# Which engine issues which of a pair's sixteen block moves in a sparse attention kernel

**Profile.** The page is one execution under the profiler, slowest core; times in us unless marked ns, Lnnn a source line. Parts: engine busy times, 40 slices in busy tenths (PEclk is TensorE's granted clock), DMA queues, the critical chain, the costliest instruction groups (busy, mean ns, idle before and its releaser), DMA issues.

```text
span 998.7 us, 18146 instructions
## 1 busy us (share of the span) xinstructions
PE 958.6 (96%) x6592; PEld 854.7 (86%) x6592; DVE 647.2 (65%) x1628; ACT 415.8 (42%) x984; POOL 500.6 (50%) x592
## 2 busy tenths in 40 slices
PE   5989979999999999999999999999999999999998
PEld 3545558778787878888999999999999999999998
DVE  5989899889998989813333333323857647557544
ACT  4667577666766666524323232323312203102110
POOL 2668788676767657505434242433634515326312
PEclk9999999999999999999999999999999999999999
DMA  7589897858686877567272222222310200200001
GB/s 265 169 253 307 234 281 195 251 160 246 184 256 180 244 198 204 156 192 285 72 263 96 95 65 87 88 95 95 107 51 1 96 1 12 85 1 30 20 1 48
DMA packets 54648, 141.57 MB, mean 142 GB/s; under 512 B 8480, under 2 KB 23840, under 8 KB 52768
## 3 DMA queue, kind: packets, MB, share of 16 engines
q1 hardware_dynamic: 43568, 107.97, 34.3%
q10 hardware_dynamic: 10992, 32.45, 11.5%
HBM read 72.23 MB, written 25.69 MB: 98 GB/s over the span
## 4 chain that ended last, share of the span: by engine, by line
PE 72%; DVE 11%; DMA 8%; issue 3%; SPq 2%; ACT 2%; POOL 1%; ACTq 1%; POOLq 0%
PE psum L919 18%; PE psum L879 12%; PE psum L864 11%; PE psum L931 10%; PE psum L823 10%; PE psum L785 6%; PE psum L766 4%; DMA zbuf<-ybuf 4%; DVE nmx L1200 3%; DVE e_ring L1213 3%; DMA yp<-g_raw 2%; SPq L588 2%; DVE g_raw L1246 1%; DMA k_raw<-k 1%; PE psum L837 1%
## 5 line engine op out<-in xcount | busy, mean ns | idle before, releaser
L1424 POOL TENSOR_TENSOR g<-g_raw,g 128x288 fp32r<-128x288 f32 x160 | 133.6, 847 | 226.6 <-ACT g L1069 210.3
L1453 POOL TENSOR_SCALAR e_ring<-e_ring,rden,uni 128x576 f32<-128x576 f32 x144 | 119.3, 828 | 61.0 <-DVE rden L1224 53.4
L1022 ACT ACTIVATE e_ring<-psum,nmx 128x576 f32<-128x576 f32 x144 | 106.8, 742 | 74.1 <-DVE nmx L1200 73.7
L766 PE MATMUL psum<-ks,qs 128*128 128x288 f32 x640 | 125.9, 323 | 10.7 <-DVE qs L1189 8.8
L1065 ACT ACTIVATE g_raw<-psum 128x288 f32<-128x288 f32 x128 | 52.7, 412 | 178.4 <-PE psum L864 158.7
L766 PEld LDWEIGHTS psum<-ks,qs 128*128 128x128 f32 x640 | 95.7, 191 | 35.6 <-issue 28.8
L1200 DVE TENSOR_REDUCE nmx<-psum 128x1 f32<-128x576 f32 x144 | 108.6, 754 | 23.5 <-PE psum L766 22.8
L1246 DVE SCALAR_TENSOR_TENSOR g_raw<-g_raw,beta_sb,psum 128x288 f32<-128x288 f32 x128 | 64.9, 510 | 83.6 <-ACT g_raw L1065 83.2
L1213 DVE SCALAR_TENSOR_TENSOR e_ring<-psum,thr,e_ring 128x576 f32<-128x576 f32 x144 | 114.9, 798 | 3.3 <-ACT e_ring L1022 3.1
L785 PE MATMUL psum<-zbuf,vs 128*64 128x320 f32 (+1 forms) x640 | 105.7, 426 | 9.4 <-DMA zbuf<-ybuf 9.4
L1232 DVE STREAM_TRANSPOSE ybuf<-e_ring 128x576 f32<-128x576 f32 x144 | 110.6, 768 | 0.0
(11 more groups left out here) (91 smaller groups left out, 1379.9 us busy)
## 6 DMA issues: line engine op xcount, KB each, us to landing
zbuf<-ybuf SPq DMA_DIRECT2D x96, 180.0 KB, 4.0
zbuf<-ybuf SPq DMA_DIRECT2D x96, 144.0 KB, 4.2
xy<-xs SPq DMA_DIRECT2D x12, 1152.0 KB, 5.4
raw_a<-weights SPq DMA_DIRECT2D x49, 256.0 KB, 5.9
q_raw<-q ACTq DMA_DIRECT2D x16, 576.0 KB, 5.4
k_raw<-k ACTq DMA_DIRECT2D x15, 576.0 KB, 8.0
xs<-x_hl SPq DMA_DIRECT2D x28, 288.0 KB, 5.9
zbuf<-ybuf ACTq DMA_DIRECT2D x32, 180.0 KB, 5.2
```

The costliest lines, as they stand in the source:

```text
L766: last = mm(dst, qs[:, par, at:at + P], ks[:, par, part, h, cols], start=(m == 0), stop=(m == 2 * len(terms) - 1))
L1424: sub = lambda out_, a, hi: nc.gpsimd.tensor_tensor(out_, a, hi.bitcast(F32), ALU.subtract)
L1453: nc.gpsimd.tensor_scalar(e, e, rden[:, i:i + 1], uni[:, i:i + 1], ALU.mult, ALU.add)\
```

**Old kernel.**

- median of 3 runs: 1004.67 us
- the profiled execution: 1000.88 us, span 998.7 us
- busy PE / DVE / ACT / POOL: 958.6 / 647.2 / 415.8 / 500.6 us
- DMA moved over the span: 141.57 MB, mean 142 GB/s
- share of the chain by engine: PE 72%, DVE 11%, DMA 8%, issue 3%, SPq 2%, ACT 2%, ACTq 1%
- moves, issue to landing, median: 4.3 us

**Reference program.**

```python
scores = scale * np.matmul(q, k.transpose(0, 1, 3, 2))
thresh = np.max(scores, axis=-1, keepdims=True) - tau
scores = np.where(scores >= thresh, scores, -1000000000.0)
attn = np.exp(scores - np.max(scores, axis=-1, keepdims=True))
attn = attn / (np.sum(attn, axis=-1, keepdims=True) + 1e-09)
x = np.matmul(attn, v)                        # then (tokens, heads * head_dim)
h = x @ w_in                                  # 512 -> 2048
x = (np.maximum(h, 0.0) + alpha * np.minimum(h, 0.0)) @ w_out
y = ((x @ w1) * (x @ w2)) @ w3 @ w_out2       # 512 -> 1024 -> 1024 -> 512
```

**Modification.** For each half y SyncE issued six moves in one step, and ScalarE one in each of two steps. Now SyncE issues the four with b = 0 (out of partitions 0 to 63) in one step, and ScalarE those with b = 1 (out of partitions 64 to 127), two in each of two steps. The steps, the waits and the counts of the semaphores stay. A pair's count goes from 12 and 4 to 8 and 8.

```diff
-SP_MOVES = [(0, 0), (1, 2), (0, 1), (1, 3), (0, 2), (1, 0)]
-ACT_MOVES = [(0, 3), (1, 1)]
+SP_MOVES = [(0, 2), (0, 0), (0, 3), (0, 1)]
+ACT_MOVES = [[(1, 0), (1, 2)], [(1, 1), (1, 3)]]
...
-                act.dma_start(*move(n, y, *ACT_MOVES[half])).then_inc(s_z[y], 16)
+                for b, c in ACT_MOVES[half]:
+                    act.dma_start(*move(n, y, b, c)).then_inc(s_z[y], 16)
```

**Outcome.** Slower: a run takes 2.4% more time than it did.

The changed kernel takes 1030.12 us (median of 4 runs, 1026.93 to 1034.54) where the kernel before takes 1005.54 us beside it. The ratio is 1.0238, with a 95% interval of 1.0183 to 1.0293: it is slower by some 24 us. The profiled executions have spans of 998.7 and 1027.5 us; they lie further apart than the medians, as the one of before (1000.88 us) was quicker than its median.

A forecast was written before the change was run, and what follows sets the result against it. It took PE and DVE to hand each other the time from 120 to 225 us, and PE to be nearly full to 445 us. 1004.67 - 3 + 2.5 + 1.5 gave about 1005.7 us, range 998 to 1014 us.

The forecast's parts named there:

- no measurable change as the likeliest outcome: Whole kernel: time within 0.3% of before, chance 0.37; slower by over 0.3% had 0.36, faster by over 0.3% 0.27.
- That the moves matter only in the attention stage: Attention stage, to about 445 us: the only part of the kernel where the moves were said to matter.
- That from 225 to 445 us little can be won: Attention stage, 225 to 445 us: PE is busy 214.50 of 220 us, so little can be won.
- That SyncE's lighter load gives back 3 us of the 5.9 us: PE's value products (L785): with four SyncE issues a half the last leaves earlier, gaining 3 us of 5.9 us waited.
- That the 64 new issues cost 0.52 us each, nearly hidden under the exponential, with 2.5 us in the chain: ScalarE, attention stage: 64 more issues, 33 us in all, mostly hidden; 8 full steps at 0.3 us give 2.5 us.
- That the later last move costs 1.5 us of PE's wait: Second half of a pair: two ScalarE moves leave behind two others and the keys' load; 1.5 us more PE wait.
- The strongest way to slower, late moves in every pair, 1012 us: ScalarE's last second-half moves land about 0.6 us late in 16 pairs: some 10 us less 3 gained; no separate chance.

**Why the prediction was wrong.**

The kernel took 1030.12 us (ratio 1.0238, 1.0183 to 1.0293), 24 us more than before; I had forecast 1005.7 us, in a range of 998 to 1014 us, with no measurable change as the likeliest outcome.

**The main cause: ScalarE now issues eight DMAs a pair instead of four. While it issues, its own work stands, and the moves that it issues land too late for TensorE.** The runs put about half of the 24 us to each of the two.

*Its own work stands.* ScalarE's program is in order, and the exponential that VectorE's mask waits for is in it. With all sixteen moves on SyncE the time was 991.39 us, 13 us below the 1004.25 us of the kernel before beside it, though PE stood idle ahead of its value products for as long as before (9.0 and 9.4 us): four issues a pair less on ScalarE were worth that without PE waiting less for moves. With eight idle copies a pair put on ScalarE in that kernel, behind the waits that its moves had there, it was 1006.94 us, about 17 us more by the ratios, though ScalarE carried no move. With ScalarE's four moves cut in two, so that it issued eight with the bytes of before, it was 1014.62 us, some 11 us over before. In each of these last two 3.5 to 3.9 us of the rise stood ahead of the value products (12.9 us of idle time), so they may be transfers and not ScalarE. With the changed kernel's eight issued four in a row, PE stood idle ahead of its value products for less time than before (7.3 us) and it still took 1034.31 us: there ScalarE's cast waited 50.0 us for issues. In the changed kernel that wait is 19.2 us, before it was 0.9 us.

*The moves land too late.* In the changed kernel PE stood idle ahead of the value products for 22.0 us, where before it was 9.4 us. The eight issues with the bytes of before gave ratio 1.0106 and the change 1.0238; the 1.3 points between them, about 13 us, go with the moves that went over to ScalarE, and the idle time ahead of the value products differs by 9.1 us between these two kernels (12.9 and 22.0 us). Whether it is the bytes on ScalarE's queue or the places in its program at which the moves leave that makes them late stays open. The load of the keys between the two halves' moves is not it: with that load given to SyncE the idle time was still 21.0 us. (The time then was 1017.25 us, ratio 1.0144, some 9 us better; the keys' own issue, 920 ns in the median where it was 567 before, had left ScalarE.) That lateness can by itself cost much was seen when SyncE issued the same moves in the changed order and steps: 1030.17 us, with 36.1 us of idle time ahead of the value products and no wait of ScalarE for an issue. But there the moves were later than in the changed kernel, and SyncE's other transfers were held up with them.

A part of the time that these waits cost is the clock: PE's 6592 matmuls took 966.5 us where before they took 958.6, and the granted clock had a mean of 0.988 where it was 0.995.

Point by point:

- *That the moves matter only in the attention stage:* right. The first matmul of the loop at L864 behind it starts 28.4 us later (448.8 and 477.2 us), and the profiled spans differ by 28.8 us.
- *That from 225 to 445 us little can be won, as PE is busy 214.50 of 220 us:* right for a gain, but I took from it that little could be lost there. PE's busy time in that stretch fell to 200.57 us, 13.93 us less: a nearly full engine has no slack in which a new wait could hide.
- *That SyncE's lighter load gives back 3 us of the 5.9 us that PE waited for its moves:* all 5.9 us went, as far as the profile can tell the two queues' moves apart. But the wait of a half ends with the last of eight moves, and the last was now ScalarE's.
- *That the 64 new issues cost 0.52 us each, nearly hidden under the exponential, with 2.5 us in the chain:* this is the step that failed. 0.52 us was right for one issue in a step. Two in a row took 1.88 us at 119.85 us in the changed kernel, and four in a row 5.06 us in the kernel that issued them so. The exponential takes 0.74 us and hides one. The sequence stuck out by 1.24 us at 119.85 us, where I had counted 0.3 us in 8 steps. This term was sized at 2.5 us; the two kernels that add issues to ScalarE and no bytes of moves measured some 11 and 17 us, 3.5 and 3.9 us of that ahead of the value products.
- *That the later last move costs 1.5 us of PE's wait:* the direction was right and the size was not; this is the second term that failed. PE's idle time ahead of the value products rose by 12.6 us (9.4 to 22.0) with the 5.9 us for SyncE's moves already gone: 14.7 us are put to ScalarE's moves, where it was 3.5, and 7.1 us to issue.
- *That PE's matmuls themselves take as long as before,* which the sum assumed: wrong by 7.9 us between the two profiled executions, with a lower mean of the granted clock.
- *The strongest way to slower, late moves in every pair, 1012 us:* the right kind of cost, and about half of the cause; the other half, ScalarE's own standing still, was in my sum with 2.5 us.
- *That the new grouping of the moves by source partitions is harmless,* which the sum assumed: nearly. With the counts of before and the new split and order the kernel took 1006.85 us, ratio 1.0028.

The Trainium skill says on the page "DMA: Bandwidth & Descriptors", in the section "Issuing engines are not separate DMA queues", that DMAs started by different engines run on the same 16 DMA engines and that starting them on several engines only saves the sequencers' time for starting. The runs fit the first half: sixteen moves on one queue took 991.39 us and none of the splits over two queues beat it. That starting takes little time beside the transfer, which the section adds, is not what decided here: beside a landing of 4 to 6 us an issue of 0.6 us is small, but on ScalarE it fell into a loop whose step took 2.8 us in the mean before (144 exponentials, started from 11.6 to 418.9 us).

**What to carry to other kernels.**

Before moving DMA issues to a compute engine, look at what stands behind them in its program and how long two in a row take, not only how long one does; one issue hid under an instruction of 0.74 us here, and the second did not. Splitting transfers evenly over two queues was no gain here, where SyncE only issues and had time to spare: SyncE alone was the fastest of all the splits that were tried. And a wait for several DMAs ends with the latest one, so a saving on the earlier ones was worth nothing here, as the change made the last one later. Last, where the engine of the matmuls is nearly full, count a new wait at more than its length if the clock falls behind it, as it did here.

**What the runs showed of the hardware.**

- Issues that follow each other on ScalarE are longer than a single one, whatever bytes they carry. The median was 514 ns with one a step (at most 1058 ns), and 606 to 614 ns with two a step, for copies of 16 KB (at most 1316 ns) as for half moves and whole moves (at most 1909 and 2002 ns). Mostly it is the second that is long: in the changed kernel two at 66.22 us took 0.51 and 1.61 us, two at 45.02 us 0.52 and 1.30 us. What makes it longer was not isolated.
- Small writes to off-chip memory went with longer landing times on both queues. Eight DMAs a pair, each of 32 rows of 4 bytes to off-chip memory, 0.02 MB more written in all (25.69 to 25.71 MB), made a kernel of 991.39 us take 1122.94 us; with rows of 512 bytes inside the on-chip memory as many DMAs gave 1006.94 us. TensorE waited 60.8 us for the moves on the other queue where it had been 7.9 us, and the key load landed in 11.2 us (median) where it took 6.6 us without the writes. The Trainium skill states on the page "DMA: Bandwidth & Descriptors", in its section "Specifications", that a transfer under 512 bytes is done by reading, modifying and writing; the runs differ in the kind of memory as well as in the size of a row, so they fit this and do not prove it.
- TensorE's granted clock fell behind waits. In the changed kernel it was 0.50 from 305 to 308 us, its lower level of 1.2 GHz, behind 2.03 us of idle time that ended at 304.32 us; PE was busy all of these 3 us with 13 matmuls. Over the whole kernel as many matmuls as before took 966.5 us, where they had taken 958.6.
